# First routed layer: which operands of VectorE's chain lie in PSUM, where GpSimd's scatters and gathers stand, and list steps moved by one product

### What is the reference?

```python
logits = x @ w_gate                       # 3072 x 8
order = np.argsort(-logits.flatten())     # all (token, expert) pairs, best first
for idx in order:                         # greedy: a token goes to its best expert with room
    tok, e = idx // E, idx % E
    if assigned[tok] >= 0 or counts[e] >= cap:   # cap = 3072 // 8 = 384
        continue
    assigned[tok] = e; counts[e] += 1
for e in range(E):
    h = np.maximum(x[assigned == e] @ w1[e], 0.0)
    out[assigned == e] = h @ w2[e]
```

### What was edited?

- VectorE: `un`, `cand`, `star_sum`, `upper_b` and a tile of ones for the scans move from SBUF to PSUM (bank `p_a`). The steps of `compare_few`, `bounds`, `close` and `close_list` then read one tensor from SBUF each and the other from PSUM. `choices`, `compare` and `gates` keep two SBUF operands.
- GpSimd: `gather(e+1)` stands after 6 of 8 `low_w2` pieces of expert e, not after all; `scatter(e-1)` stands before `low_w1(e+1)`, not after. The semaphore of the scatters is split in two by the parity of the expert.
- VectorE's order: `close_list`, `remaining`, `choices`, `list_bases` and `list_rows` come one `low_hidden` sooner; `places` comes right after `gates`, before `first_bound`.
- TensorE's order: `pivots`, `list_bases` and `list_rows` come one product sooner in the first half of a turn, `count` to `codes_few` one to three products sooner in the second; the tiles of logits come one product later.

```diff
-        best, v, un, eid = (sb(n, [P, NT]) for n in ("best", "v", "un", "eid"))
+        best, v, eid = (sb(n, [P, NT]) for n in ("best", "v", "eid"))
-        cand, bar, bits = (sb(n, [P, C8]) for n in ("cand", "bar", "bits"))
+        bar, bits = (sb(n, [P, C8]) for n in ("bar", "bits"))
...
-        dead, same, closing = (p_a[:, 2 * P + 32 * i:2 * P + 32 * i + n] for i, n in enumerate((NT, NT, NE)))
+        dead, same, closing, un, ones_p, cand, star_sum, upper_b = (
+            p_a[:, 2 * P + 32 * i:2 * P + 32 * i + n] for i, n in enumerate((NT, NT, NE, NT, NT, C8, 1, 1)))
...
             for e in range(NE):
-                low_w2(e, range(FT))
+                low_w2(e, range(0, 6))
                 if e + 1 < NE:
                     gather(e + 1)
+                low_w2(e, range(6, FT))
+                if e:
+                    scatter(e - 1, range(CT), e - 1)
                 if e + 1 < NE:
                     low_w1(e + 1, range(FT))
-                if 0 < e < NE - 1:
-                    scatter(e - 1, range(CT), e - 1)
             low_w2(NE, range(FT))
-            scatter(NE - 2, range(CT), NE - 2)
...
                 if kn:
                     reached(kn)
-                    first_bound(kn)
                 if e:
                     gates(e - 1, e - 1, slice(0, CT))
+                    places(e - 1, e - 1, slice(0, CT), p_s[:, 32:32 + CT * NE])
+                if kn:
+                    first_bound(kn)
                 if e + 1 < NE:
                     row_tile(e + 1, 0)
                 if kn:
                     compare_few(kn)
-                if e:
-                    places(e - 1, e - 1, slice(0, CT), p_s[:, 32:32 + CT * NE])
...
-                    if f == 4:
+                    if f == 3:
                         if kn:
                             pivots(kn, 0)
                         if e + 2 < NE:
                             list_bases(e + 1)
...
-                        if (j, f) == (0, 6) and kn:
+                        if (j, f) == (0, 4) and kn:
                             count(kn)
...
-                        if (j, f) == (1, 4) and kn:
+                        if (j, f) == (1, 3) and kn:
                             pivots(kn, 1)
...
-                        if (j, f) == (1, 7) and kn:
+                        if (j, f) == (1, 6) and kn:
                             count_few(kn)
```

More of the change, by code:

```diff
@@ L643, in routed_layer @@
         M, eq = sh.L, sb("eq", [P, NT, NE])
-        best, v, un, eid = (sb(n, [P, NT]) for n in ("best", "v", "un", "eid"))
+        best, v, eid = (sb(n, [P, NT]) for n in ("best", "v", "eid"))
         choice = sb("choice", [P, NE, NT], BF)
-        pivot, lower, upper, upper_b, star, star_sum, code, missed = (
-            sb(n, [P, 1]) for n in ("pivot", "lower", "upper", "upper_b", "star", "star_sum", "code", "missed"))
+        pivot, lower, upper, star, code, missed = (
+            sb(n, [P, 1]) for n in ("pivot", "lower", "upper", "star", "code", "missed"))
         prow, scr, scr_bar = (sb(n, [P, P]) for n in ("prow", "scr", "scr_bar"))
@@ L697, in routed_layer @@
         (xT_psum, xh_done, xT_done, up_psum, hh_done, h_done, down_psum, y_done, yT_psum, yT_done,
-         lg_psum, lg_max, ex_done, choice_done, rank_psum, place_done, scattered, total_psum, padded) = (
+         lg_psum, lg_max, ex_done, choice_done, rank_psum, place_done, total_psum, padded) = (
             sem(n) for n in "xT_psum xh_done xT_done up_psum hh_done h_done down_psum y_done yT_psum yT_done "
-                            "lg_psum lg_max ex_done choice_done rank_psum place_done scattered total_psum padded".split())
+                            "lg_psum lg_max ex_done choice_done rank_psum place_done total_psum padded".split())
+        scattered = [sem(f"scattered{i}") for i in range(2)]
         block = ctx.enter_context(nc.Block())
@@ L750, in _ @@
                 load_w2(sp, sh, a["moe2_w2"][s])
-            sp.wait_ge(scattered, 16 * NT)
+            for x in scattered:
+                sp.wait_ge(x, 16 * NT // 2)
             load_rows(sp, raw[:, 0, :, :], sh.xs2[0:CAP, :], sh.first_in)
@@ L770, in scatter @@
                     pool.indirect_dma_start(sh.xs2, bass.IndirectOffsetOnAxis(place_i[:, e % 2, j:j + 1], 0), y[:, e % 2, j, :],
-                                            None).then_inc(scattered, 16)
+                                            None).then_inc(scattered[e % 2], 16)
             def low_w1(s, pieces):
@@ L783, in _ @@
             for e in range(NE):
-                low_w2(e, range(FT))
+                low_w2(e, range(0, 6))
                 if e + 1 < NE:
                     gather(e + 1)
+                low_w2(e, range(6, FT))
+                if e:
+                    scatter(e - 1, range(CT), e - 1)
                 if e + 1 < NE:
                     low_w1(e + 1, range(FT))
-                if 0 < e < NE - 1:
-                    scatter(e - 1, range(CT), e - 1)
             low_w2(NE, range(FT))
-            scatter(NE - 2, range(CT), NE - 2)
             for j in range(CT):
                 scatter(NE - 1, [j], NE - 1 + j)
-            pool.wait_ge(scattered, 16 * NT)
+            for x in scattered:
+                pool.wait_ge(x, 16 * NT // 2)
         @block.scalar
@@ L834, in keep @@
                 if e >= 2 and j == 0:
-                    act.wait_ge(scattered, 16 * CT * (e - 1))
+                    act.wait_ge(scattered[e % 2], 16 * CT * (e // 2))
                 nc.scalar.activation(y[:, e % 2, j, 0:DM], down_bank(e, j)[:, 0:DM], ACT.Copy).then_inc(y_done, 1)
@@ L855, in _ @@
                         result(e - 1, f)
-                    if f == 5 and kn:
+                    if f == 4 and kn:
                         pivot_row(kn)
-                    if f == (5 if e + 2 < NE else 1) and e + 1 < NE:
+                    if f == (4 if e + 2 < NE else 1) and e + 1 < NE:
                         sides(e + 1)
@@ L889, in _ @@
             go = dve.alloc_register("rt_go")
-            V.memset(un[:, :], 0.0)
-            V.memset(star_sum[:, :], 0.0)
+            V.memset(un, 0.0)
+            V.memset(star_sum, 0.0)
             V.memset(upper[:, :], BIG)
@@ L895, in _ @@
             V.memset(half_t[:, :], 0.5)
+            V.memset(ones_p, 1.0)
             V.memset(tiny[:, :], 1e-9)
@@ L948, in compare_few @@
                 dve.wait_ge(piv_psum, test(k + 1, 0))
-                V.max(cand[:, :], p_a[:, 0:P])
+                V.max(cand, p_a[:, 0:P])
                 d()
-                V.tensor_tensor(above8[:, :, :], cand[:, :].unsqueeze(1).to_broadcast([P, NT, C8]),
+                V.tensor_tensor(above8[:, :, :], cand.unsqueeze(1).to_broadcast([P, NT, C8]),
                                 v[:, :].unsqueeze(2).to_broadcast([P, NT, C8]), ALU.is_le).then_inc(above8_ready, 1)
@@ L1003, in search @@
                     to_all(cand)
-                    V.tensor_tensor(a8, cand[:, :].unsqueeze(2).to_broadcast([P, C8, NT]),
+                    V.tensor_tensor(a8, cand.unsqueeze(2).to_broadcast([P, C8, NT]),
                                     v[:, :].unsqueeze(1).to_broadcast([P, C8, NT]), ALU.is_le)
@@ L1038, in search @@
                     d()
-                    V.tensor_tensor_reduce(fresh8[:, :], cand[:, :], fresh8[:, :], 1.0, upper[:, :], ALU.add, ALU.min, upper[:, :])
+                    V.tensor_tensor_reduce(fresh8[:, :], cand, fresh8[:, :], 1.0, upper[:, :], ALU.add, ALU.min, upper[:, :])
                     V.tensor_reduce(star[:, :], bar[:, :], AX.X, ALU.add)
@@ L1082, in close @@
                 V.tensor_scalar(order_i[0:1, k:k + 1], star[0:1, :], -1.0, float(NE), ALU.mult, ALU.add).then_inc(order_ready, 1)
-                V.tensor_tensor(star_sum[:, :], star_sum[:, :], star[:, :], ALU.add)
+                V.tensor_tensor(star_sum, star_sum, star[:, :], ALU.add)
                 V.tensor_scalar(upper[:, :], lower[:, :], 1.0 + 2.0 ** -22, 1e-30, ALU.mult, ALU.add)
-                V.tensor_scalar(upper_b[:, :], lower[:, :], 1.0 - 2.0 ** -22, 1e-30, ALU.mult, ALU.add)
+                V.tensor_scalar(upper_b, lower[:, :], 1.0 - 2.0 ** -22, 1e-30, ALU.mult, ALU.add)
                 d()
@@ L1089, in close @@
                     V.tensor_tensor(M[:, :, :], M[:, :, :], per_tile(closing), ALU.add)
-                    V.tensor_tensor(upper[:, :], upper[:, :], upper_b[:, :], ALU.max)
+                    V.tensor_tensor(upper[:, :], upper[:, :], upper_b, ALU.max)
                 d()
@@ L1095, in close_list @@
                 g = k % 2
-                V.scalar_tensor_tensor(un[:, :], listed[:, :], NEG, un[:, :], ALU.mult, ALU.add)
+                V.scalar_tensor_tensor(un, listed[:, :], NEG, un, ALU.mult, ALU.add)
                 if k < NE - 2:
                     V.tensor_reduce(best[:, :], M[:, :, :], AX.X, ALU.max)
-                V.tensor_tensor_scan(run[:, g, :], one_t[:, :], listed[:, :], 0.0, ALU.mult, ALU.add)
```

(64 more changed lines are left out.)

### Where does the old version spend its time?

The page is one execution under the profiler, slowest core; times in us unless marked ns, Lnnn a source line. Parts: engine busy times, 40 slices in busy tenths (PEclk is TensorE's granted clock), DMA queues, the critical chain, the costliest instruction groups (busy, mean ns, idle before and its releaser), DMA issues. The chain is left out here.

```text
span 798.1 us, 16700 instructions
## 1 busy us (share of the span) xinstructions
PE 708.3 (89%) x5161; PEld 663.5 (83%) x5161; DVE 513.1 (64%) x1484; ACT 293.0 (37%) x764; POOL 408.0 (51%) x550
## 2 busy tenths in 40 slices
PE   0899999999547797979797898988999999999996
PEld 0799999999327696969697898965999999999996
DVE  5669899998557667777776343372655466465552
ACT  4322222222023443525252453532443345345440
POOL 8567887787025736464555657460505054151451
PEclk9999999999557999999999998999999999999998
DMA  8756767661652223333343433274725263361610
GB/s 280 189 151 188 190 183 193 191 187 48 202 178 84 97 80 105 97 121 92 113 133 102 137 105 124 81 236 141 238 74 180 60 179 117 130 198 29 204 36 19
DMA packets 99643, 109.60 MB, mean 137 GB/s; under 512 B 39053, under 2 KB 83726, under 8 KB 99568
## 3 DMA queue, kind: packets, MB, share of 16 engines
q1 hardware_dynamic: 88384, 84.27, 36.3%
q0 software_dynamic: 4080, 12.61, 4.5%
q10 hardware_dynamic: 7104, 11.80, 4.4%
HBM read 89.45 MB, written 20.02 MB: 137 GB/s over the span
## 5 line engine op out<-in xcount | busy, mean ns | idle before, releaser
L560 POOL TENSOR_TENSOR parts_w2l<-all_w,parts_w2h 128x320 fp32r<-128x320 f32 x128 | 114.9, 914 | 193.8 <-ACT parts_w2h L547 193.5
L620 DVE SCALAR_TENSOR_TENSOR l_hl<-bank,l_hh 128x384 fp32r<-128x384 f32 (+1 forms) x168 | 82.9, 494 | 112.0 <-ACT l_hh L616 111.1
L616 ACT ACTIVATE l_hh<-bank 128x384 fp32r<-128x384 f32 (+1 forms) x168 | 74.1, 441 | 177.9 <-PE bank L601 177.9
L597 PE MATMUL bank<-l_xh,parts_w1h 128*128 128x384 f32 x256 | 92.4, 361 | 0.7 <-issue 0.7
L598 PE MATMUL bank<-l_xl,parts_w1h 128*128 128x384 f32 x256 | 87.5, 342 | 0.0
L599 PE MATMUL bank<-l_xh,parts_w1l 128*128 128x384 f32 x256 | 87.3, 341 | 0.0
L607 PE MATMUL bank<-parts_w2h,l_hh 128*128 128x320 f32 x232 | 74.6, 321 | 0.0
L608 PE MATMUL bank<-parts_w2l,l_hh 128*128 128x320 f32 x232 | 71.7, 309 | 0.0
L609 PE MATMUL bank<-parts_w2h,l_hl 128*128 128x320 f32 x232 | 71.6, 309 | 0.0
L1484 PE MATMUL bank<-parts_w2h,l_hh 128*128 128x320 f32 x192 | 69.3, 361 | 0.0
L1486 PE MATMUL bank<-parts_w2h,l_hl 128*128 128x320 f32 x192 | 63.2, 329 | 0.0
(11 more groups left out here) (254 smaller groups left out, 1848.9 us busy)
## 6 DMA issues: line engine op xcount, KB each, us to landing
all_w<-in_moe_w SPq DMA_DIRECT2D x16, 1024.0 KB, 5.4
all_w<-in_moe_w SPq DMA_DIRECT2D x10, 1280.0 KB, 6.9
all_w<-in_moe_w SPq DMA_DIRECT2D x32, 256.0 KB, 6.3
all_w<-in_moe_w ACTq DMA_DIRECT2D x6, 1280.0 KB, 7.0
att_kT<-in_kT SPq DMA_DIRECT2D x24, 256.0 KB, 2.7
att_qD<-in_qT SPq DMA_DIRECT2D x48, 128.0 KB, 3.0
att_qT<-in_qT SPq DMA_DIRECT2D x24, 256.0 KB, 3.1
rows<-tok_pad SPq DMA_DIRECT2D x8, 483.0 KB, 7.3
```

Source lines behind the costliest of these rows:

```text
L560: ops.tensor_tensor(sh.w2l[:, r, p, :], sh.w2[:, p, :], sh.w2h[:, r, p, :].bitcast(FP), ALU.subtract).then_inc(sh.w2_low, 1)
L597: T.matmul(dst, sh.w1h[:, r, k, f], xh[:, k, :], start=k == 0, stop=False)
L616: return nc.scalar.activation(hh, src, ACT.Relu)
L620: return nc.vector.scalar_tensor_tensor(hl, src, 0.0, hh.bitcast(FP), ALU.max, ALU.subtract)
```

### How fast was the old version?

| Kernel before | |
|---|---|
| median of 3 runs | 792.49 us |
| profiled execution, its own time | 799.81 us |
| its span in the profile | 798.1 us |
| TensorE busy | 708.3 us (89%) |
| VectorE busy | 513.1 us (64%) |
| GpSimd busy | 408.0 us (51%) |
| ScalarE busy | 293.0 us (37%) |
| mean granted clock of TensorE | 0.948 |

### Did it help?

Run time went down by 4.0%.

The kernel after takes 760.99 us (median of 4 runs, 757.71 to 765.76), against 791.98 us before, from runs on the same chip. The ratio is 0.9595 with a 95% interval of 0.9501 to 0.9689, so it is faster by about 4%.

The account below looks back on a forecast made before the run. TensorE has the most work in the first layer. Nearly all of 20.1 us, 6 us of clock and half of 13.2 us make 32 us; less 10 us of new waits, about 22 us remain: 771 us, range 760 to 784.

Parts of the forecast that it names:

- The held addition as the cause: VectorE's addition in `gates`: 5.96 us, ending with GpSimd's `low_w1` subtractions, delays `compare_few` and causes TensorE's 20.1 us candidate wait.
- Moving `gates` out of the way without mending its operands: `low_w1` waits behind the scatters, so `gates` ends before it starts; VectorE's steps beside `low_w1` have one SBUF operand each.
- nearly all of TensorE's 20.1 us of waits for the candidates: First layer, five searching turns and the start: nearly all of the 20.1 us wait for the search's candidates should go.
- Gathers start about 2 us sooner, which takes perhaps half of 13.2 us: TensorE's first-layer waits for gathered rows: an earlier gather start removes perhaps half of 13.2 us.
- About 1.2 us a turn, 6 in all: Some ten down products after a wait take 0.47 instead of 0.31 us; avoiding this saves 6 us in all.
- New waits of 1.5 to 2 us a searching turn: `first_bound` now follows `gates` and `places`, and `count` comes sooner than the compares: 10 us lost in all.
- The way to a slower time: Delayed subtractions reach the next turn's `choices` or `compare`, holding 6 us or more a turn: about 800 us; chance 0.06.

### Why the prediction had the direction and most of the mechanism right and the size too small

**The main cause of the 31 us.** GpSimd's eight subtractions for the low parts of w1 run some 7.7 us without a gap, and a step on VectorE that reads two tensors from SBUF was held, where it came among them, until the last of them ended. Before, in the four middle turns, this hit an addition of 128x3 numbers in `gates` (5.96 us, 0.16 after), and TensorE waited 14.7 us behind it for the search's candidates; in the start and the first turn it hit `compare_few` itself (3.18 and 2.86 us, 0.36 after), for another 5.3 us. Of these 20.1 us 1.5 are left after. Both halves of the change are needed for that. With all the new orders but the operands back in SBUF the kernel took 791.41 us, no less than before (791.74): the hold moved to the last step of `bounds`, 5.29 us in place of 0.16. With the operands in PSUM and all the old orders it took 786.24 us: `compare_few` was free, and the addition was still held 5.92 us. Together they take 760.99. With the operands in PSUM and only the scatters back behind the subtractions it took 781.95, by a hold on `compare` (6.24 us for two steps, 3.41 with the scatters ahead).

The Trainium skill, "SBUF — State Buffer", section "Who interferes with whom", says that a VectorE instruction with two SBUF inputs contends with a GpSimd instruction that reads SBUF, and one with at most one SBUF input, outside certain modes, does not. The traces agree: the last step of `bounds` took 5.29 us with two inputs in SBUF and 0.16 us with one of them in PSUM, both beside the same subtractions.

**The held addition as the cause: right for 14.7 of the 20.1 us.** The prediction put the whole wait down to the addition, and read that from one coincidence, that the addition and the subtractions ended within 0.02 us of each other. In the four middle turns it was so. The other 5.3 us, in the start and the first turn, were holds of `compare_few`, and moving `gates` could not have mended them: with the operands alone in PSUM and all the old orders 0.2 us of them were left. This part of the term came out too, but not for the reason given.

**Moving `gates` out of the way without mending its operands: right, as one half.** The prediction moved `gates` ahead of the subtractions and said that what then stands beside them has one SBUF operand a step, but gave the operands no price of their own. The runs give them one: without them the orders bring nothing on balance (791.41 us).

**The sum, term by term.** The prediction had nearly all of TensorE's 20.1 us of waits for the candidates, 6 us for products at the lower clock, half of its 13.2 us of waits for gathered rows, and 10 us of new waits: 22 us net. In the stretch of the first list and first layer the two profiles show 18.6 (20.1 - 1.5), 10.7 (what the waits leave of the whole), 13.2, and 8.9 us of new waits: 33.6 net.

- *"Gathers start about 2 us sooner, which takes perhaps half of 13.2 us"* is one step that failed. The gathers start 4.7 us sooner, counted from the turn's first product (345.44 - 332.18 = 13.3 us in place of 376.65 - 358.67 = 18.0), because two subtractions now stand behind them and the list is ready sooner (12.9 us into the turn in place of 16.1). The longest such wait before was 3.3 us, so all of them went. With the gathers alone put back behind the eight subtractions the wait was 10.8 us again and the kernel took 768.77 us.
- *"About 1.2 us a turn, 6 in all"* for the clock is the other. It was ten products of 0.31 in place of 0.47 us after each of five waits for candidates. (Ten times 0.16 would be 1.6; the products overlap, and their starts, 0.27 us apart in place of 0.15, give the 1.2.) TensorE's busy time in the stretch fell from 270.3 to 259.3 us. In the five searching turns the estimate was near: they gave 7.4 us, 1.38 of it in the middle turn from 358.67 to 396.41 us. The rest is from the two turns that search for nothing and wait for rows, which gave 4.4 us: the granted clock was 0.95 and 0.90 in them before, and 1.00 after. The last turn took 1.0 back.
- *New waits of 1.5 to 2 us a searching turn*, for the moved `first_bound` and the sooner `count`, came near in total by luck and were wrong in place. The four middle turns show 0.5 us each. The last turn holds 5.1 us, which the prediction did not see.

**What was given back.** In the last turn GpSimd's scatters now stand ahead of its eight subtractions for the next layer's w2, where they stood behind them. These now start as VectorE comes to `route`. The timelines of VectorE and GpSimd there, in the kernel after:

```profile
478.24 6.62 DVE L1154 TENSOR_TENSOR l_lg<-l_eq,l_top 128x8 f32<-128x8 f32 x1
...
478.24 6.59 POOL L560 TENSOR_TENSOR parts_w2l<-all_w,parts_w2h 128x320 fp32r<-128x320 f32 x8
```

A subtraction of 128x8 numbers in `route`, which still reads two SBUF tiles, takes 6.62 us where it took 0.36 before, and TensorE waits 5.1 us for the choices behind it. It is the same hold in a place that the change opened. With the scatters alone put back behind the subtractions the step took 0.37 us, TensorE waited 1.7 us, and the turn took 30.98 us in place of 34.38 (29.23 before). So the place of the scatters costs some 3 us here, while it wins more in the turns before.

**The way to a slower time did not come.** It needed the delayed subtractions to reach `choices` of the next turn. After, they end 3.2 us into the turn (335.33, with the turn's start at 332.18), and `choices` starts at 338.21. With the scatters alone put back three of the w1 subtractions came sooner, right behind two of w2, and did hold `compare`: TensorE waited 2.67 us a turn for it, and the kernel took 781.95 us.

**Left open.** The moves on VectorE (`places` before `first_bound`) and on TensorE (`count`, `pivots` and the list steps sooner) were not undone one by one, and neither was one on ScalarE that goes with them (`pivot_row` and `sides` come one product sooner). Nor was the smaller change tried of moving one operand of the addition in `gates` to PSUM and leaving all orders. Nor is it shown why, with the scatters put back, a wait of 2.67 us was followed by a granted clock of 0.91 over the turn, while with the operands back in SBUF a wait of 3.86 us went with about 0.95, and with the gathers put back behind all eight pieces one turn with a wait of 2.9 us stayed at 1.00.

### What carries over to other kernels?

When a tiny VectorE step shows a time of several microseconds, look at what ends together with it on GpSimd, and count the SBUF tensors that the step and all steps behind it read: here, moving the first held step without mending the next handed the hold to the next one with two SBUF inputs, and nothing was won (791.41 us). Check every place where the reordered GpSimd run lands, the last turn too. And price a wait of TensorE above its own length: here 22.9 us less of waits brought 33.6 us, since products at the lower clock went with them.

### What did the runs show of the hardware that was not expected?

In most places a hold lasted for GpSimd's unbroken run, not for one of its instructions. Each subtraction takes about 0.97 us (7.79 us for eight), yet the step in `bounds` was held 5.29 us and `route` 6.62 us, to the end of eight. It was not so everywhere. In the last turn of the kernel before, the timelines of GpSimd and VectorE show the eight w2 subtractions without a gap too, and the step of `route` among them free after 0.36 us:

```profile
523.82 7.94 POOL L560 TENSOR_TENSOR parts_w2l<-all_w,parts_w2h 128x320 fp32r<-128x320 f32 x8 [6.89 <-ACT parts_w2h L547]
...
525.65 0.36 DVE L1149 TENSOR_TENSOR l_lg<-l_eq,l_top 128x8 f32<-128x8 f32 x1
```

No two-input step of `route`, `gates` and `places` among these took longer than 0.76 us, and each held one ended with the subtraction then running. A pause for inputs from ScalarE doesn't explain it: the last of these was ready at 526.26. What differs is that VectorE's own eight subtractions for w1 had just held GpSimd's first one, 2.17 us in place of 0.86; whether that decides it is not shown. The Trainium skill, "SBUF — State Buffer", section "SBUF: two separate sides", describes the lock as taken for the whole instruction. The last turn before agrees with that; in the searching turns VectorE was kept out for the whole run of instructions.

TensorE's granted clock was the second surprise. In turns with 0.5 us of waits it stayed at 1.00, its level of 2.4 GHz; in most turns with waits of 3 to 5 us it fell to the level of 1.2 GHz for a while (0.50 from 365 to 371 us with the scatters put back, after TensorE's wait of 2.67 us), 0.90 to 0.95 over the turn, and a down product took 0.47 us in place of 0.31. With the scatters put back this cost more than the waiting did: the waits grew by 11.3 us over the kernel after (41.2 against 29.9), the busy time by 15.6 us (274.9 against 259.3).
